# Second layer: three of seven products accumulated by TensorE onto banks already read, in place of sums on VectorE

## What was changed

The seven products get a new order and three banks: X (bank 4 or 7 by the pair's parity), Y (5) and Z (6). M3, M5 and M6 are accumulated onto bank X and M4 onto bank Y, after ScalarE or VectorE has read what was in the bank. ScalarE makes three copies from PSUM per pair in place of one and reads the last SiLU's input straight from bank X; VectorE makes three sums in place of seven; all seven X_hi splits of the next chunk are on VectorE.

```diff
-        A11, A12, S2, S3, S1, S4, A22, A21 = range(8)
+        A11, S1, A12, S2, S4, S3, A22, A21 = range(8)
...
+        def X_bank(n):
+            return 4 if n % 2 == 0 else 7
+        Y_BANK, Z_BANK = 5, 6
...
 # TensorE, pair(n)
-                M_product(n, 0)
-                M_product(n, 1)
...
-                    M_product(n, 2)
-                    then(0)
-                    M_product(n, 3)
-                    then(1)
-                for o in range(4, OPS):
-                    M_product(n, o)
-                    then(o - 2)
-                for k in range(OPS - 2, 8):
-                    then(k)
+                M_product(n, 0, X, True)
+                pe.wait_ge(C12_done, n)
+                M_product(n, 1, Y_BANK, True)
+                pe.wait_ge(C11_done, n)
...
+                M_product(n, 2, Z_BANK, True)
+                then(0)
+                pe.wait_ge(e_done, n + 1)
+                M_product(n, 3, X, False)
+                pe.wait_ge(v_done, n + 1)
+                M_product(n, 4, Y_BANK, False)
+                then(1)
+                then(2)
+                pe.wait_ge(w_done, n + 1)
+                M_product(n, 5, X, False)
+                then(3)
+                then(4)
+                pe.wait_ge(C22_done, n + 1)
+                M_product(n, 6, X, False)
+                then(5)
+                then(6)
+                then(7)
...
 # ScalarE, pair(n); the four X_hi splits that stood here are gone
+                copy_part(n, e_done, 0, X_bank(n), C11_done)
+                copy_part(n, v_done, 1, Y_BANK, C22_done)
...
+                silu(n, 0, 0, 0, C11_done)
+                copy_part(n, w_done, 3, X_bank(n), C12_done)
+                split_g_hi(n, 0, 0, 0)
+                silu(n, 1, 0, 1, C12_done)
+                split_g_hi(n, 1, 0, 1)
+                silu(n, 2, 1, 1, C22_done)
+                split_g_hi(n, 2, 1, 1)
...
+                silu(n, 3, 1, 0, M[6])
+                split_g_hi(n, 3, 1, 0)
...
 # VectorE
+            def combine(n, k, f, s, o, got, bank, taken, done):
                 dve.wait_ge(M[o], n + 1)
+                dve.wait_ge(got, n + 1)
...
+                nc.vector.tensor_tensor(h[:, f, s, :], part[:, taken, :], PS[:, bank, 0:CW], ALU.add).then_inc(done, 1)
...
+                def prepare(*ops):
+                    if p == FP - 1 and c < NC - 1:
+                        for o in ops:
+                            split_X_hi(c + 1, o)
...
+                combine(n, 0, 0, 0, 2, e_done, Z_BANK, 0, C11_done)
+                prepare(0, 1, 2)
+                combine(n, 1, 0, 1, 4, w_done, Y_BANK, 2, C12_done)
                 split_g_lo(n, 0, 0, 0)
+                prepare(3, 4)
+                combine(n, 2, 1, 1, 5, v_done, X_bank(n), 1, C22_done)
+                split_g_lo(n, 1, 0, 1)
+                prepare(5)
+                split_g_lo(n, 2, 1, 1)
+                prepare(6)
                 split_g_lo(n, 3, 1, 0)
```

More of the change, by code:

```diff
@@ L169, in build @@
         x3_act, x3_dve, x3_stored, xr_in = sem("x3_act"), sem("x3_dve"), sem("x3_stored"), sem("xr_in")
-        T0_step, T_step, X0_hi_done, X_lo_done = (sem(n) for n in ("T0_step", "T_step", "X0_hi_done", "X_lo_done"))
-        X_hi_act, X_hi_dve = sem("X_hi_act"), sem("X_hi_dve")
+        T0_step, T_step, X_hi_done, X_lo_done = sem("T0_step"), sem("T_step"), sem("X_hi_done"), sem("X_lo_done")
         ab_done, a_copied, h_done = sem("ab_done"), sem("a_copied"), sem("h_done")
@@ L177, in build @@
         M = [sem(f"M{o}_done") for o in range(OPS)]
-        U1_done, U2_done, U3_done, U4_done = (sem(f"U{k}_done") for k in range(1, 5))
-        C11_done, C12_done, C21_done, C22_done = (sem(f"C{k}_done") for k in (11, 12, 21, 22))
-        M_free = [U1_done, C11_done, U2_done, U3_done, C22_done, C12_done, C21_done]
+        e_done, v_done, w_done = sem("e_done"), sem("v_done"), sem("w_done")
+        C11_done, C12_done, C22_done = sem("C11_done"), sem("C12_done"), sem("C22_done")
         silu_done, hi2_done, lo2_done, y2_done = sem("silu_done"), sem("hi2_done"), sem("lo2_done"), sem("y2_done")
@@ L268, in split_blocks_lo @@
                              ALU.subtract).then_inc(done, 1)
-        X_ORDER_0 = [0, 1, 5, 4, 3, 2, 6]
+        X_ORDER_0 = [0, 2, 4, 1, 5, 3, 6]
         X_HI_AT = [(NC - 1) * FT + f for f in (2, 3, 4, 7, 8, 9, 10)]
         X_LO_AT = [(NC - 1) * FT + f for f in (3, 4, 5, 8, 9, 10, 11)]
-        X_T0 = {4: 1, 3: 2, 2: 3, 6: 4}
+        X_T0 = {1: 1, 5: 2, 3: 3, 6: 4}
         ORDER = [NC - 2, 0, 1, 2, 3, NC - 1]
@@ L283, in operand @@
             if j == 0:
-                return [x3[:, 0, 0], x3[:, 1, 0], x3[:, 1, 1], x3[:, 0, 1], x3[:, 0, 0], x3[:, 1, 1], x3[:, 1, 0]][o]
-            return [xr[:, 0, 0], xr[:, 1, 0], x_sum[:, 1], x_sum[:, 2], x_sum[:, 0], xr[:, 1, 1], x_sum[:, 3]][o]
+                return [x3[:, 0, 0], x3[:, 0, 0], x3[:, 1, 0], x3[:, 1, 1], x3[:, 1, 1], x3[:, 0, 1], x3[:, 1, 0]][o]
+            return [xr[:, 0, 0], x_sum[:, 0], xr[:, 1, 0], x_sum[:, 1], xr[:, 1, 1], x_sum[:, 2], x_sum[:, 3]][o]
         def split_X0_hi(act, n):
@@ L294, in split_X0_hi @@
                 act.wait_ge(T0_step, X_T0[o])
-            nc.scalar.activation(X_hi[:, o], operand(0, o), ACT.Copy).then_inc(X0_hi_done, 1)
+            nc.scalar.activation(X_hi[:, o], operand(0, o), ACT.Copy).then_inc(X_hi_done, 1)
         def split_X0_lo(pool, n):
             o = X_ORDER_0[n]
-            pool.wait_ge(X0_hi_done, n + 1)
+            pool.wait_ge(X_hi_done, n + 1)
             nc.gpsimd.tensor_tensor(X_lo[:, o], operand(0, o), X_hi[:, o].bitcast(F32), ALU.subtract).then_inc(X_lo_done, 1)
@@ L307, in wait_g_free @@
                 eng.wait_ge(y1_done, halves(n // FT, n % FT, 1))
-        def M_bank(n, o):
-            return 4 + (OPS * n + o) % 4
+        def X_bank(n):
+            return 4 if n % 2 == 0 else 7
+        Y_BANK, Z_BANK = 5, 6
         def g_set(n):
@@ L535, in fft_round, with three @@
                     last.then_inc(round_done, 1)
[L538 to L542, removed]
+            def three(dst, a_hi, a_lo, b_hi, b_lo, first=True, final=True, done=None, onto_closed=False):
+                nc.tensor.matmul(dst, a_hi, b_lo, start=first, stop=False, skip_group_check=onto_closed)
+                nc.tensor.matmul(dst, a_lo, b_hi, start=False, stop=False, skip_group_check=onto_closed)
+                last = nc.tensor.matmul(dst, a_hi, b_hi, start=False, stop=final, skip_group_check=onto_closed)
                 if done is not None:
@@ L585, in phase, with M_product @@
                                 second_product(n // FT, n % FT, s, t)
-            def M_product(n, o):
+            def M_product(n, o, bank, first):
                 c, p = divmod(n, FP)
-                if c == 0 and o == 0:
+                if c == 0:
                     pe.wait_ge(A_lo_pool, p + 1)
@@ L594, in M_product @@
                     pe.wait_ge(X_lo_done, OPS * c + (OPS if c == 0 else o + 1))
[L595 to L601, removed]
+                three(PS[:, bank, 0:CW], A_hi[:, p, o], A_lo[:, p, o], X_hi[:, o], X_lo[:, o], first=first, done=M[o],
+                      onto_closed=not first)
             def last_product(n, f, s, t):
@@ L615, in last_product @@
                 if t == 0:
-                    pe.wait_ge(lo2_done, 4 * n + (1, 3, 4, 2)[q])
+                    pe.wait_ge(lo2_done, 4 * n + (1, 2, 4, 3)[q])
                 hi, lo = g_set(n)
@@ L628, in then @@
                         last_product(n - 1, k // 2 % 2, k // 4, k % 2)
-                M_product(n, 0)
-                M_product(n, 1)
+                X = X_bank(n)
                 if n == 0:
-                    then(0)
-                    then(1)
-                    M_product(n, 2)
-                    M_product(n, 3)
[L636 to L640, removed]
-                for o in range(4, OPS):
-                    M_product(n, o)
-                    then(o - 2)
-                for k in range(OPS - 2, 8):
-                    then(k)
+                    pe.wait_ge(g_done, halves(NC - 1, FT - 2, 1))
+                elif n > 1:
+                    pe.wait_ge(silu_done, 4 * (n - 1))
+                if n == 1:
+                    pe.wait_ge(g_done, halves(NC - 1, FT - 1, 1))
+                M_product(n, 0, X, True)
+                pe.wait_ge(C12_done, n)
+                M_product(n, 1, Y_BANK, True)
+                pe.wait_ge(C11_done, n)
+                if n == 0:
+                    pe.wait_ge(g_done, halves(NC - 1, FT - 1, 1))
+                M_product(n, 2, Z_BANK, True)
[15 more added lines that the diff above has]
+                then(7)
             G_products()
@@ L789, in phase, with copy_part, split_g_hi @@
                         split_wo2_hi(act, WO2_AT[at])
+            def copy_part(n, done, o, bank, free):
+                act.wait_ge(M[o], n + 1)
+                act.wait_ge(free, n)
```

(46 more changed lines are left out.)

## What the kernel has to compute

```python
def reference(x, w_in1, w_out1, alpha, w_in2, w_out2):
    x = np.fft.fft(np.fft.fft(x, axis=1), axis=2).real   # 2 x 3008 x 256
    x = x.reshape(6016, 256)
    h = x @ w_in1                                        # 256 -> 2048
    x = (np.maximum(h, 0) + alpha * np.minimum(h, 0)) @ w_out1
    h = x @ w_in2                                        # the second layer
    return (h / (1 + np.exp(-h))) @ w_out2
```

## Where the time went without the edit

| | before |
|---|---|
| median of 3 runs | 970.09 us (968.86 to 970.09) |
| the profiled execution | 968.5 us, span 966.7 us |
| mean granted TensorE clock | 0.996 |
| PE matmuls | 941.6 us busy (97%), 4028 |
| VectorE (DVE) | 760.5 us (79%), 1124 |
| ScalarE (ACT) | 580.8 us (60%), 953 |
| GpSimd (POOL) | 404.7 us (42%), 374 |

### Its profile

How to read it: one execution, slowest core, us unless ns; L and a number is a source line. 1 busy time by engine, 2 the same in 40 slices (tenths; PEclk the granted TensorE clock), 3 DMA queues, 4 the chain that set the end, 5 groups by cost and what they waited for, 6 DMA issues and landing times.

```text
span 966.7 us, 11987 instructions
## 1 busy us (share of the span) xinstructions
PE 941.6 (97%) x4028; PEld 758.9 (78%) x4028; DVE 760.5 (79%) x1124; ACT 580.8 (60%) x953; POOL 404.7 (42%) x374
## 2 busy tenths in 40 slices
PE   6899999999979999999999999999999999999998
PEld 3458888878768888878888888888888888888886
DVE  5989999799689899899767867776677687668664
ACT  3558667667566666668755654655565556556544
POOL 4959777768656666579313320310031031012000
PEclk9999999999989999999999999999999999999999
DMA  9361111011110010000200020020001002001001
GB/s 348 141 220 51 33 55 33 18 58 33 53 46 22 11 44 1 11 1 12 108 12 1 1 86 0 1 86 1 1 22 64 1 1 86 1 1 43 1 1 44
DMA packets 22566, 42.28 MB, mean 44 GB/s; under 512 B 4068, under 2 KB 18276, under 8 KB 21736
## 3 DMA queue, kind: packets, MB, share of 16 engines
q1 hardware_dynamic: 22504, 41.51, 12.2%
HBM read 27.09 MB, written 14.41 MB: 43 GB/s over the span
## 4 chain that ended last, share of the span: by engine, by line
PE 89%; DVE 4%; POOL 3%; DMA 1%; ACT 1%; issue 1%; SPq 0%; DVEq 0%; ACTq 0%
PE PS L540 29%; PE PS L541 29%; PE PS L542 29%; PE PS L501 2%; DVE PS L980 1%; PE PS L532 1%; DMA u_mid<-mid_scratch 1%; ACT neg L768 1%; DVE a_sb L973 1%; DVE h L991 1%; DMA w_raw<-w_in_dram 1%; POOL g_lo L1109 1%; POOL folded L1095 0%; POOL folded L1079 0%; POOL ab L1087 0%
## 5 line engine op out<-in xcount | busy, mean ns | idle before, releaser
L540 PE MATMUL PS<-g_lo,wo_hi 128*128 128x502 f32 x768 | 300.1, 391 | 1.7 <-DVE x L947 1.2
L542 PE MATMUL PS<-g_hi,wo_hi 128*128 128x502 f32 x768 | 299.9, 391 | 0.0
L541 PE MATMUL PS<-g_hi,wo_lo 128*128 128x502 f32 x768 | 299.7, 390 | 0.0
L1109 POOL TENSOR_TENSOR g_lo<-h,g_hi 128x502 fp32r<-128x502 f32 x192 | 243.3, 1289 | 118.6 <-ACT g_hi L773 118.5
L793 ACT ACTIVATE h<-h 128x502 f32<-128x502 f32 x192 | 118.5, 617 | 159.4 <-DVE h L1008 159.4
L1008 DVE TENSOR_TENSOR h<-part,PS 128x502 f32<-128x502 f32 x192 | 125.7, 676 | 80.7 <-PE PS L542 73.8
L768 ACT ACTIVATE neg<-PS,slope 128x502 f32<-128x502 f32 x192 | 129.8, 680 | 89.9 <-DVE PS L980 86.4
L540 PEld LDWEIGHTS PS<-g_lo,wo_hi 128*128 128x128 f32 x768 | 144.9, 189 | 33.4 <-issue 2.6
L541 PEld LDWEIGHTS PS<-g_hi,wo_lo 128*128 128x128 f32 x768 | 145.2, 189 | 30.0
L542 PEld LDWEIGHTS PS<-g_hi,wo_hi 128*128 128x128 f32 x768 | 144.9, 189 | 30.1
L1003 DVE TENSOR_TENSOR g_lo<-h,g_hi 128x502 fp32r<-128x502 f32 x192 | 133.5, 714 | 21.7 <-ACT g_hi L799 21.4
(11 more groups left out here) (101 smaller groups left out, 933.0 us busy)
## 6 DMA issues: line engine op xcount, KB each, us to landing
xin<-xfold_dram SPq DMA_DIRECT2D x6, 1032.0 KB, 9.2
out_dram<-stage SPq DMA_DIRECT2D x12, 502.0 KB, 3.1
x_scratch<-x SPq DMA_DIRECT2D x5, 1004.0 KB, 3.9
xr<-x_scratch SPq DMA_DIRECT2D x5, 1004.0 KB, 6.2
stage<-w_out_dram SPq DMA_DIRECT2D x16, 256.0 KB, 3.0
uv_scratch<-uv_out SPq DMA_DIRECT2D x4, 753.0 KB, 5.2
uv<-uv_scratch SPq DMA_DIRECT2D x6, 502.0 KB, 3.1
w_raw<-w_in_dram SPq DMA_DIRECT2D x8, 256.0 KB, 7.7
```

What stands on the lines that cost most here:

```text
L540: nc.tensor.matmul(dst, a_hi, b_lo, start=first, stop=False)
L541: nc.tensor.matmul(dst, a_lo, b_hi, start=False, stop=False)
L542: last = nc.tensor.matmul(dst, a_hi, b_hi, start=False, stop=final)
L1109: nc.gpsimd.tensor_tensor(g_lo[:, i, s, :], h[:, i, s, :], g_hi[:, i, s, :].bitcast(F32), ALU.subtract).then_inc(lo1_done, 1)
```

## Forecast, written ahead of the run

The prediction took TensorE to bound the second layer: removed sums bring nothing, and 1.6 us of idle TensorE in each of five pairs adds 8 us to 970 us. It forecast 978 us, range 970.5 to 983.

## Timing with the edit

New time over old: 1.0079, so slower.

| | before | after |
|---|---|---|
| median of four runs each | 969.48 us | 977.11 us |
| ratio after / before, 95% interval | | 1.0079 [1.0061, 1.0096] |
| profiled span | 966.7 us | 974.1 us |
| mean granted clock | 0.996 | 0.993 |
| second layer in the trace | 499.23 us | 506.42 us |

The change makes the kernel slower by 0.8%, some 7.6 us. The last row is the distance from the start of the first matmul with X_lo to the start of the last matmul of the kernel (462.95 to 962.18 us before, 462.75 to 969.17 us after); it leaves out everything ahead of the second layer, and 7.19 us of the loss lie in it.

The account below looks back on a forecast made before the run.

Parts of the forecast that it names:

- TensorE bounds the layer, so fewer sums on VectorE bring nothing: Second layer: matmuls busy throughout at full clock; three sums taken from VectorE, 0.68 us each, already fit in TensorE's shadow.
- In an ordinary pair the new chain from M5 over the sum to M6 fits into two other products: Ordinary pairs: M5 ninth, M6 twelfth; two products, 1.36 us, cover one sum of 0.68 us and its start; no wait.
- Copies to X_hi wait for a running POOL subtraction: Last pair of a chunk, on VectorE: a copy takes 0.42 us alone, but 1.50 us behind a running POOL subtraction.
- the strongest way to no loss: Copies slip in between POOL's subtractions at 0.42 us each; the read ends before M6 is due; time stays at 970 us.
- The size: 1.6 us in each of five places, 8 us: Last pair of a chunk, five times: sum on M5 ends 544.25, M6 due 542.7; TensorE idles 1.6 us each, 8 us.
- The first pair of the layer and the tail: under 0.3 us: The first pair of the second layer and the kernel's tail should cost under 0.3 us.

## Afterwards

### Why the prediction was right

The forecast was 978 us, slower, for one cause; 977.11 us were measured, and the runs bear the cause out. The main cause: in five of the 48 pairs TensorE's M6, which now accumulates onto a bank that VectorE must have read first, waits for that read, because five copies to X_hi were put ahead of it on VectorE and two of them sit behind running POOL subtractions (1.50 and 1.48 us in place of 0.42; the g_lo subtraction between them 0.96 in place of 0.68). Each place delays the matmuls by 1.39 us, 7.0 us in five, of the 7.19 us by which the second layer grew.

Point by point:

- *TensorE bounds the layer, so fewer sums on VectorE bring nothing.* Right, though the forecast counts three sums taken from VectorE where the diff takes four of seven; its own sum has no term that hangs on it. VectorE's busy time fell from 760.5 to 661.9 us. With the accumulation kept and no copy ahead of VectorE's third sum of a pair (the one on M5, which M6 waits for), the kernel took 969.66 us, ratio to the kernel before 1.0006 [0.9996, 1.0015]: neither gain nor loss.
- *In an ordinary pair the new chain from M5 over the sum to M6 fits into two other products.* Right. The trace of the changed kernel has five waits for that sum, all in the last pair of a chunk. With four of the copies back on ScalarE and three behind that sum, and likewise with POOL's subtraction cut to 16 columns, the second layer took 499.56 us against 499.23 before. So the whole new chain is worth 0.33 us in 48 pairs in these traces, and the intervals of the times hold no loss at all as well.
- *Copies to X_hi wait for a running POOL subtraction.* Right, and needed for the loss. With POOL's subtraction cut to 16 columns, the copies took 0.42 us in the same place, and the kernel 969.51 us. This was also what the strongest way to no loss rested on: the copies at 0.42 us each. It was the right condition, and in the changed kernel it did not come about.
- *The size: 1.6 us in each of five places, 8 us.* A little too much: 1.39 us and 7.0 us. The term that was mis-sized is the lateness of the third sum: counted from the end of the first sum, its end was put at 6.05 us and came at 5.86, and M6 was put at 4.5 us and was due at 4.63, so the sum was 1.23 us late, not 1.55. The forecast left out what this wait adds behind it: 0.06 us from the sum's end to M6, and 0.10 us by which M6's first matmul held the second longer than usual (0.33 in place of 0.23). The two misses go opposite ways, so the size came out closer than its terms: that much is luck.
- *The first pair of the layer and the tail: under 0.3 us.* Not settled. No matmul of the first pair waits. From the start of the last matmul to the end of the trace it is 4.54 us before and 4.95 after, but 4.63 to 5.03 us in the four other kernels with the accumulation, so no part of it is shown to be the change's.

Neither half of the cause is enough by itself. All seven copies on VectorE in the old kernel, without accumulation, took 969.27 us although two of them in each such pair were just as long (1.49 us): there TensorE needs nothing soon that stands behind them. And with the copies left where they collide, two more products ahead of M6 brought the time to 970.22 us, 0.15% [0.05, 0.24] above the kernel before. Putting three copies behind the third sum, with all else the same, gave 972.19 us: the wait of M6 went, and one of 0.49 us came up at M5 of the next pair, since the last g_lo and the next first sum were now late.

### What to carry to other kernels

Where a saturated engine is made to wait for a reader, look at what stands ahead of that reader in its queue, in the rare stage as well as in the common one: here the average pair had slack, and 5 pairs of 48 set the loss, while the freed 99 us of VectorE were worth nothing. Price an instruction by its duration beside its neighbours, not alone: the shortest and the longest of one line (in the kernel before, five of the ten copies from x_sum took 0.42 us and five 1.50) show a collision before any change is made. When such a reader is late, three ways were shown to be enough or nearly so: put four of the seven copies on another engine and the rest behind the reader (969.66 us), put more independent work between (970.22), or put some of the late work behind it (972.19, less good, as that work delays something else).

### What the runs showed of the hardware

Collisions of VectorE and POOL go by the form of the instruction. The copy from SBUF to SBUF takes 0.42 us alone and 1.25 to 1.50 us behind a POOL subtraction that is running. The g_lo subtraction, with both inputs in SBUF, takes 0.68 us alone and up to 1.76 us (in the run with three copies behind the third sum). The sum that reads PSUM stayed at 0.66 to 0.68 us in all 144 cases of the changed kernel. POOL's own subtraction takes 1.07 to 1.10 us where nothing holds it up and up to 1.74 us otherwise (both in the kernel before). Which engine goes first was regular in all five pairs of the changed kernel: where VectorE has several copies in a row, after a copy that POOL waits for, one more copy passes in 0.42 us, and the next is held until the subtraction ends.

The Trainium skill, page "SBUF — State Buffer", section "SBUF: two separate sides", says that VectorE and GpSimd share one pair of ports as an exclusive lock, that a VectorE instruction in a 2-port performance mode, or one with two SBUF inputs against a GpSimd instruction that reads SBUF, needs it, and that whichever starts first holds it for its whole length while the other blocks fully. The trace agrees as to the blocking: the copy that started at 538.33 us ended 0.28 us after the subtraction that ended at 539.55, and the g_lo that started at 540.34 ended 0.54 us after the one that ended at 540.76. No run shows which mode the copy runs in.

Accumulating onto a bank that VectorE or ScalarE has just read costs TensorE next to nothing where the read is in time: 0.33 us in 499, for 192 products (four in each of 48 pairs).
